# Attention in tiles of 64 queries by 192 keys, with its loads reordered and eight weight blocks split during it

### Which function is being tuned?

```python
def reference(...):
    # attention: q, k, v are (4, 8, 576, 64)
    scores = scale * np.matmul(q, k.transpose(0, 1, 3, 2))
    mask = (rel >= 0) & (rel < 128)
    scores = np.where(mask, scores + bias[None], -1000000000.0)
    attn = np.exp(scores - np.max(scores, axis=-1, keepdims=True))
    attn = attn / (np.sum(attn, axis=-1, keepdims=True) + 1e-09)
    x = rows_of(np.matmul(attn, v))                       # (2304, 512)
    # dense layer: w_in (512, 2048), w_out (2048, 512)
    h = x @ w_in
    g = np.where(h >= 1, h, np.where(h <= -1, 0.0, (h + 1) ** 2 / 4.0))
    x = g @ w_out
    # routed layer: rows with x @ w_skip > 0 go to the expert of their largest gate logit
    out = x.copy()
    out[do_compute] = xc + gate_w * (relu(xc @ w1[e]) @ w2[e])
```

### What was edited?

- Scores are computed for 64 queries and the 192 keys that they can see. Two groups of 64 queries fill the 128 partitions. Where the second head of a pair is concerned the keys are stored rotated by 64, which makes two matmuls out of one (three in the first tile). A stage has 12 score matmuls where it had 4.
- Six transposes per stage in place of eight; the product with the values is 16 matmuls of 64 columns in place of 8 of 128. A second copy of the values, offset by 64 rows, is loaded beside the first.
- Bias, exponentials and scaling work on 192 columns a head. The row sums are handled for each half tile.
- The result of the product is copied out one pass later, from one buffer of two banks in place of two of one.
- Eight weight blocks, one every third stage from stage 13, are split during attention by ScalarE (upper) and GpSimd (lower). None is left for the drain.
- The lower parts of the first chunk's activations come one stage after the upper parts, and the loads of queries, keys, values, bias and weights are put in another order.

```diff
-T_BACK, PV_BACK = 3, 4
-ORDER = (0, 2, 1, 3)
+T_BACK, PV_BACK, MIX_BACK = 3, 4, 5
 PZ = 4
 VR = 4
+HQ = P // 2
+KW = P + HQ
+QUADS = 4
+SIDE = (0, 1, 1, 0)
...
-        EARLY = {NG - 10: 0, NG - 8: 1, NG - 6: 2, NG - 4: 3}
-        DRAIN = range(4, 6)
-        DENSE_STEP = {f: range(6 + 3 * f, min(9 + 3 * f, 32)) for f in range(9)}
+        LOADED_AFTER = {4: (0, "in"), 8: (0, "out"), 9: (1, "in"), 10: (1, "out")}
+        EARLY = {13 + 3 * b: b for b in range(8)}
+        FIRST_SPLIT = NG - 5
+        DENSE_STEP = {f: range(8 + 3 * f, min(11 + 3 * f, 32)) for f in range(8)}
 ...
-            sp.dma_start(bias[:, :, 0, :], base_d).then_inc(s["base_in"], 16)
+            sp.dma_start(bias_edge[:, 0, 0:2, :], base_d[:, 0, :, :]).then_inc(s["base_first"], 16)
             load_q(0)
             load_k(0)
             load_q(1)
             load_k(1)
+            sp.dma_start(bias_late[:, :, 0:2, :], base_d[:, 2:4, :, :]).then_inc(s["base_rest"], 16)
+            sp.dma_start(bias_edge[:, 1, 0:2, :], base_d[:, 1, :, :]).then_inc(s["base_rest"], 16)
             sp.dma_start(cst[:, :], cst_d).then_inc(s["cst_in"], 16)
...
-            load_q(5)
-            load_k(5)
-            load_weights(0, "in")
-            load_values(4)
-            load_values(5)
-            load_weights(0, "out")
             load_q(6)
             load_k(6)
-            load_values(6)
-            load_weights(1, "in")
-            load_values(7)
-            load_values(8)
-            load_weights(1, "out")
-            for t in range(9, NT):
+            for t in range(4, NT):
+                load_shifted(t)
                 load_values(t)
...
-            pool.wait_ge(s["base_in"], 16)
-            for h in range(1, H):
-                nc.gpsimd.tensor_scalar(bias[:, :, h, :], bias[:, :, 0, :], 2.0 ** -h, 1.0, ALU.mult, ALU.mult).then_inc(s["bias_done"], 1)
-            def scale(t):
-                if t % PERIOD == SEAM + 1:
-                    for g in (2 * t, 2 * t + 1):
-                        pool.wait_ge(s["pt_done"], PAIRS * (g - PZ + 1))
-                        nc.gpsimd.memset(probs[:, g % PZ, :, 0:P // 2], 0.0).then_inc(s["edge_cleared"], 1)
-                pool.wait_ge(s["den_step"], 2 * t + 2)
-                for h in range(H):
-                    p = probs[:, (2 * t + h // HG) % PZ, h % HG, columns(t)]
-                    nc.gpsimd.tensor_scalar(p, p, rden[:, t % 2, h:h + 1], 1.0, ALU.mult, ALU.mult).then_inc(s["scaled"], 1)
-            for t in range(NT):
-                scale(t)
+            def slopes(t):
+                for h in range(2, H):
+                    nc.gpsimd.tensor_scalar(bias(t, h), bias(t, h % 2), 2.0 ** (h % 2 - h), 1.0, ALU.mult, ALU.mult).then_inc(s["bias_done"], 1)
+            def scale(g):
+                pool.wait_ge(s["den_step"], 2 * g + 2)
+                for h in range(HG):
+                    p = probs[:, g % PZ, h, :]
+                    nc.gpsimd.tensor_scalar(p, p, rden[:, g % PZ, h:h + 1], 1.0, ALU.mult, ALU.mult).then_inc(s["scaled"], 1)
+            pool.wait_ge(s["base_first"], 16)
+            slopes(0)
+            pool.wait_ge(s["base_rest"], 32)
+            slopes(1)
+            def w_lower(b):
+                raw, hi, lo = (w[:, b % 4, :] for w in weights(*SPLITS[b // 4]))
+                pool.wait_ge(s["w_hi"], b + 1)
+                nc.gpsimd.tensor_tensor(lo, raw, hi.bitcast(F32), ALU.subtract).then_inc(s["w_lo_early"], 1)
+            for g in range(NG):
+                scale(g)
+                if g in BIAS_AFTER:
+                    slopes(BIAS_AFTER[g])
+                if g in EARLY:
+                    w_lower(EARLY[g])
...
-            def exps(g, n):
-                t, h = g // 2, ORDER[n]
-                act.wait_ge(s["shifted"], HG * g + n + 1)
-                if n == 0 and g % 2 == 0:
-                    after(act, s["den_step"], 2 * (t - 1))
-                p, i = probs[:, g % PZ, h, columns(t)], HG * (g % 2) + h
+            def exps(g, h):
+                act.wait_ge(s["shifted"], HG * g + h + 1)
+                if h == 0:
+                    after(act, s["den_step"], 2 * (g - PZ + 1))
+                p = probs[:, g % PZ, h, :]
                 nc.scalar.activation(p, p, ACT.Exp, bias=nmax[:, g % PZ, h:h + 1], scale=-1.0,
-                                     accum_out=sums[:, t % 2, i:i + 1]).then_inc(s["exp_done"], 1)
+                                     accum_out=sums[:, g % PZ, h:h + 1]).then_inc(s["exp_done"], 1)
             def turned_out(g):
-                width = 2 * P * len(blocks(g // 2))
-                act.wait_ge(s["pt_done"], PAIRS * g + 1)
-                after(act, s["pv_done"], g - 1)
-                nc.scalar.activation(probsT[:, g % 2, 0, 0:width], TURN[0][:, 0:width], ACT.Copy).then_inc(s["pt_act"], 1)
+                act.wait_ge(s["pt_done"], 2 * g + 1)
+                after(act, s["pv_done"], QUADS * (g - 1))
+                nc.scalar.activation(probsT[:, g % 2, 0:HG * P], TURN[0][:, :], ACT.Copy).then_inc(s["pt_act"], 1)
             def attention(i):
                 g, turned = stage(i, 0), stage(i, T_BACK)
-                for n in range(HG):
+                for h in range(HG):
                     if g is not None:
-                        exps(g, n)
-                    if n == 0 and turned is not None:
+                        exps(g, h)
+                    if h == 0 and turned is not None:
                         turned_out(turned)
...
-                if i in (NG - 5, NG - 3):
-                    split_upper(0, (i - NG + 5) // 2)
-            for b in DRAIN:
-                w_upper(b)
+                if i in (FIRST_SPLIT, FIRST_SPLIT + 2):
+                    split_upper(0, (i - FIRST_SPLIT) // 2)
...
-            def shift(g, n):
-                t, h = g // 2, ORDER[n]
-                hh = HG * (g % 2) + h
-                kind = 1 if t % PERIOD == SEAM else 0
-                dve.wait_ge(s["scores_done"], HG * g + 3 + h % 2)
-                if g < 2:
-                    if n == 0 and g == 0:
-                        dve.wait_ge(s["base_in"], 16)
-                    after(dve, s["bias_done"], hh)
-                if n == 0:
-                    after(dve, s["pt_done"], PAIRS * (g - PZ + 1))
+            def shift(g, h):
+                t, hh = g // 2, HG * (g % 2) + h
+                if h == 0:
+                    dve.wait_ge(s["scores_done"], QUADS * (g + 1))
+                    after(dve, s["pt_done"], 2 * (g - PZ + 1))
+                if g == 0 and h == 0:
+                    dve.wait_ge(s["base_first"], 16)
+                if g == 2 and h == 0:
+                    dve.wait_ge(s["base_rest"], 32)
+                if t in BIAS_AT and hh > 1:
+                    dve.wait_ge(s["bias_done"], BIAS_AT[t] + hh - 1)
                 stand_alone(dve, s["dve_passed"])
-                cols = columns(t)
                 nc.vector.tensor_tensor_reduce(
-                    out=probs[:, g % PZ, h, cols], in0=SCORES[g % 2][h % 2][:, 2 * P * (h // 2) + cols.start:2 * P * (h // 2) + 2 * P],
-                    in1=bias[:, kind, hh, cols],
+                    out=probs[:, g % PZ, h, :], in0=SCORES[g % 2][h % 2][:, KW * (h // 2):KW * (h // 2) + KW], in1=bias(t, hh),
                     scale=-0.125, scalar=3.0e38, op0=ALU.add, op1=ALU.min,
                     accum_out=nmax[:, g % PZ, h:h + 1]).then_inc(s["shifted"], 1)
-            def denominators(t):
-                dve.wait_ge(s["exp_done"], H * (t + 1))
-                after(dve, s["scaled"], H * (t - 1))
-                link("den_step", 2 * t + 1, nc.vector.tensor_scalar(rsum[:, t % 2, :], sums[:, t % 2, :], 1e-9, None, ALU.add))
-                nc.vector.reciprocal(rden[:, t % 2, :], rsum[:, t % 2, :]).then_inc(s["den_step"], 1)
+            def denominators(g):
+                z = g % PZ
+                dve.wait_ge(s["exp_done"], HG * (g + 1))
+                after(dve, s["scaled"], HG * (g - PZ + 1))
+                link("den_step", 2 * g + 1, nc.vector.tensor_scalar(rsum[:, z, :], sums[:, z, :], 1e-9, None, ALU.add))
+                nc.vector.reciprocal(rden[:, z, :], rsum[:, z, :]).then_inc(s["den_step"], 1)
             def turned_out(g):
-                width = 2 * P * len(blocks(g // 2))
-                dve.wait_ge(s["pt_done"], PAIRS * g + 2)
-                after(dve, s["pv_done"], g - 1)
-                nc.vector.tensor_copy(probsT[:, g % 2, 1, 0:width], TURN[1][:, 0:width]).then_inc(s["pt_dve"], 1)
+                dve.wait_ge(s["pt_done"], 2 * g + 2)
+                after(dve, s["pv_done"], QUADS * (g - 1))
+                nc.vector.tensor_copy(probsT[:, g % 2, HG * P:HG * KW], TURN[1][:, 0:PAIRS * P]).then_inc(s["pt_dve"], 1)
             def mixed_out(g):
                 t, half = g // 2, g % 2
-                dve.wait_ge(s["pv_done"], g + 1)
+                dve.wait_ge(s["pv_done"], QUADS * (g + 1))
```

(209 more changed lines are left out.)

6 lines of the change are left out of this document (3 added, 3 removed).

### Where does the old version spend its time?

How to read it: one execution, slowest core, us unless ns; L and a number is a source line. 1 busy time by engine, 2 the same in 40 slices (tenths; PEclk the granted TensorE clock), 3 DMA queues, 4 the chain that set the end, 5 groups by cost and what they waited for, 6 DMA issues and landing times.

```text
span 548.2 us, 9666 instructions
## 1 busy us (share of the span) xinstructions
PE 517.3 (94%) x3169; PEld 452.5 (83%) x3169; DVE 367.5 (67%) x1015; ACT 226.4 (41%) x584; POOL 207.4 (38%) x273
## 2 busy tenths in 40 slices
PE   3899999778999999999999999999999999999994
PEld 3677777567898989999899989998999899999982
DVE  2888887774666238884488844888448884488842
ACT  3887886772754233223422234222342223422231
POOL 4655655342432213332433324333243332433222
PEclk9999999989799999999999999999999999999998
DMA  8598311100900011002100021000210002100021
GB/s 240 172 403 326 110 39 40 40 21 25 397 1 1 1 63 54 1 0 59 48 10 0 0 57 58 0 0 0 57 58 0 0 0 57 59 0 2 1 59 61
DMA packets 18500, 34.53 MB, mean 63 GB/s; under 512 B 2064, under 2 KB 6032, under 8 KB 18208
## 3 DMA queue, kind: packets, MB, share of 16 engines
q1 hardware_dynamic: 17952, 34.00, 18.6%
q0 software_dynamic: 512, 0.08, 0.1%
HBM read 25.34 MB, written 8.74 MB: 62 GB/s over the span
## 4 chain that ended last, share of the span: by engine, by line
PE 86%; ACT 5%; issue 3%; DVE 2%; POOL 2%; DMA 1%; SPq 0%; DVEq 0%; ACTq 0%
PE bank L1000 13%; PE bank L1002 12%; PE bank L1001 12%; PE bank L1089 12%; PE bank L1090 12%; PE bank L1088 12%; PE bank L1032 4%; PE bank L1049 4%; ACT probs L525 4%; PE bank L1019 4%; POOL probs L424 2%; DMA k_sb<-in_k 1%; ACT probsT L534 1%; ACT win_h L516 0%; ACT xt_h L550 0%
## 5 line engine op out<-in xcount | busy, mean ns | idle before, releaser
L434 POOL TENSOR_TENSOR g_l<-g_tmp,g_h 128x384 fp32r<-128x384 f32 x96 | 120.7, 1257 | 271.9 <-ACT g_h L583 258.5
L576 ACT ACTIVATE g_tmp<-g_tmp 128x384 f32<-128x384 f32 x96 | 50.3, 524 | 209.2 <-DVE g_tmp L832 209.2
L1000 PE MATMUL bank<-xt_h,win_h 128*128 128x384 f32 x384 | 130.6, 340 | 3.5 <-DVE g_tmp L837 3.5
L1002 PE MATMUL bank<-xt_h,win_l 128*128 128x384 f32 x384 | 130.2, 339 | 0.0
L1001 PE MATMUL bank<-xt_l,win_h 128*128 128x384 f32 x384 | 129.7, 338 | 0.0
L742 DVE CUSTOM_DVE_ANT_0 bank<-x_rows_sb,gates 128x512 f32<-128x512 f32 x135 | 123.9, 973 | 0.1
L1090 PE MATMUL bank<-wout_h,g_l 128*128 128x512 f32 x288 | 113.9, 395 | 0.0
L1089 PE MATMUL bank<-wout_l,g_h 128*128 128x512 f32 x288 | 113.7, 395 | 0.0
L1088 PE MATMUL bank<-wout_h,g_h 128*128 128x512 f32 x288 | 113.0, 392 | 0.0
L832 DVE TENSOR_SCALAR g_tmp<-bank 128x384 f32<-128x384 f32 x96 | 52.9, 552 | 67.7 <-PE bank L1002 66.2
L837 DVE TENSOR_TENSOR g_tmp<-bank,g_tmp 128x384 f32<-128x384 f32 x96 | 53.6, 558 | 52.8 <-ACT g_tmp L576 52.8
(11 more groups left out here) (67 smaller groups left out, 419.9 us busy)
## 6 DMA issues: line engine op xcount, KB each, us to landing
v_sb<-in_v SPq DMA_DIRECT2D x18, 256.0 KB, 3.1
out<-x_rows_sb SPq DMA_DIRECT2D x6, 768.0 KB, 3.7
win_raw<-in_w_in SPq DMA_DIRECT2D x4, 1024.0 KB, 10.8
wout_raw<-in_w_out SPq DMA_DIRECT2D x4, 1024.0 KB, 7.0
x_rows<-x_rows_sb SPq DMA_DIRECT2D x5, 769.5 KB, 5.5
q_sb<-in_q SPq DMA_DIRECT2D x2, 1536.0 KB, 8.6
k_sb<-in_k SPq DMA_DIRECT2D x2, 1536.0 KB, 12.0
gates<-in_gs_rows SPq DMA_DIRECT2D x3, 768.0 KB, 12.7
```

What stands on the lines that cost most here:

```text
L434: nc.gpsimd.tensor_tensor(g_l[:, f % 4, :], g_tmp[:, f % 2, :], g_h[:, f % 4, :].bitcast(F32), ALU.subtract).then_inc(s["g_lo"], 1)
L1000: pe.matmul(dst, ah, bh, start=(i == 0), stop=False)
L1002: last = pe.matmul(dst, al, bh, start=False, stop=end)
```

### How fast was the old version?

| what | value |
|---|---|
| median of three runs | 548.42 us |
| the profiled execution's own time | 549.84 us |
| its span | 548.2 us |
| TensorE busy with matmuls (PE) | 517.3 us, 94% |
| weight loads (PEld) | 452.5 us, 83% |
| VectorE (DVE) | 367.5 us, 67% |
| ScalarE (ACT) | 226.4 us, 41% |
| GpSimd (POOL) | 207.4 us, 38% |
| granted TensorE clock, mean | 0.986 |
| bias and maxima of one head, 128x256 (L685) | 0.398 us on VectorE |
| exponentials of one head, 128x256 (L525) | 0.481 us on ScalarE |
| scaling of one head, 128x256 (L424) | 0.467 us on GpSimd |

### Did it help?

Run time went down by 3.3%.

The changed kernel takes 530.95 us, the median of four runs (527.93 to 531.82), against 548.02 us before. The ratio is 0.967 with a 95% interval of 0.963 to 0.972, so it is faster by 17 us. The profiled execution has a span of 529.9 us where it was 548.2.

The account below looks back on a forecast made before the run. Attention was taken as bound by TensorE early and latency late; 12 us from late stages and 1.5 us from the drain made 13.5 us off 548.4, so 534.9 us, predicted as 535 with a range of 522 to 556 us.

Parts of the forecast that it names:

- scaling by half tiles: Late attention stages: scaling each half tile separately removes the 8.0 us that transposes wait in all for GpSimd's scaling.
- Attention is bound by TensorE early and by latency late: Attention: TensorE busy throughout 30 to 50 us at 2.96 us a stage; 4.1 us a stage from 90 to 130 us.
- About ten stages at 4.1 us go to 2.9 us: Late attention stages: the shorter stage time was to save 12 us.
- Its early weight blocks go to GpSimd: Late attention stages: VectorE's early weight blocks move to GpSimd, counted within the late stages' gain with no size of its own.
- The drain: From 130 to 140 us: an emptier drain gives 3.5 us at most, of which 1.5 was taken.
- The stage of "about 2.9 us": Attention on TensorE: scores 1.0 us, transposes 0.82 and product 1.1 make a stage of about 2.9 us, hardly less than before.
- The way to the other side: Attention: small matmuls cost 68 ns a record, a stage 4.6 us, ending at 564 us; slower by over 0.5% given 0.23.
- The dense layer stays as it is: Dense layer after attention: no change in its time was forecast.

### Why was the prediction right, and which terms were off?

The prediction was 535 us with a range of 522 to 556 us, and the kernel takes 530.95 us: direction and range hold, and the forecast gain was 13.5 us where 17 us came. That the sum came so near is in part luck: the term that it built on, scaling by half tiles, is worth 5.5 us alone and about 2 us beside the rest, and terms that were put too low made up for it.

The main cause is the new schedule of the weight and activation splits: eight weight blocks, one every third stage from stage 13, none left for the drain, and no lower part made by VectorE in the stage of its upper part. Put alone into the kernel before, it gives 536.77 us for 547.75, that is 11.0 us of the 17; taken alone out of the changed kernel, it gives 541.21 us for 530.95, that is 10.3 us. In the kernel before, VectorE made the lower part in the same stage in which ScalarE made the upper one. ScalarE comes to the upper part only behind the stage's exponentials, so VectorE stood at the head of its queue for 1.2 us a block (4.7 us for four) and 1.4 us per half of the activations (2.8 us for two), and the next stage's bias and maxima stood behind it. Those 7.5 us of waits are absent with the new schedule, and back (9.3 us) when it is undone in the changed kernel. The last seven attention stages, counted from the start of stage 28 to that of stage 35, take 27.8 us before and 21.4 us with the new schedule alone. Giving the early blocks' lower parts back to VectorE, but a stage behind the upper ones, took 531.99 us, which is not told apart from the changed kernel; so what pays is the schedule and not GpSimd. The schedule moves three things at once: the lower parts a stage back, the blocks to earlier stages, and the drain's blocks into attention. The traces show the first at work in the waits, but no run moves one of them alone, so their shares stay open.

Point by point:

- **"Attention is bound by TensorE early and by latency late" held.** With the old matmuls but scaling by half tiles and the new split schedule, the 90 to 110 us window passes 206 records for 159, and the kernel takes 534.48 us, 12.8 us off.
- **"About ten stages at 4.1 us go to 2.9 us" misread its rows and came near by compensation.** The windows from 90 to 130 us hold the drain and dense matmuls too: the last score starts at 116.6 us. By the starts of the scores only the last seven stages are slow, 3.97 us each. They go to 2.64 us, which is 9.3 us and not 12.
- **Scaling by half tiles "removes the 8.0 us" was mis-sized as a term.** The waits for GpSimd do vanish, but alone it gives 5.5 us (541.83 us), since late stages are still held up by the splits: 90 to 110 us passes 172 records where the new schedule alone passes 214. On top of the new split schedule it gives only about 2 us (536.77 to 534.48).
- **"Its early weight blocks go to GpSimd" was the right part of the change for a wrong reason.** The forecast put relief of VectorE's work first. The time was in VectorE's waits for ScalarE: with these blocks kept on VectorE, a stage behind ScalarE, the kernel took 531.99 us.
- **The drain was mis-sized.** The forecast took 1.5 us of 3.5 at most. From the last score to the dense layer's third step the kernel before needs 21.2 us and the changed one 16.7, which is 4.5 us. With the new split schedule alone it is 17.0 us.
- **The stage of "about 2.9 us" was mis-sized, and yet the sum suffered little.** TensorE needs 2.55 us: scores 0.73 us for the 1.0 estimated, products 1.01 for 1.1, transposes 0.81 for 0.82. At 0.55 us less than the 3.1 us before, 36 stages could save some 20 us. All that the changed kernel has beyond the two schedule steps (narrow matmuls, narrower bias, exponentials and scaling, the new load order, the single output buffer) brings 3.5 us (534.48 to 530.95).
- **Where the rest of those 20 us goes.** The comparison is with the kernel that has the old matmuls and both schedule steps. Stage 10 starts its scores at 32.6 us in the changed kernel and at 32.8 us in that one, so the first ten stages gain nothing. The other kernel's next 25 stages take 74.8 us, 2.99 us each, as some of them are narrower than the 3.1 us stage. The changed kernel takes 69.9 us for them, of which TensorE is idle for about 5 us: from 30 to 110 us it idles 5.2 us and in the other kernel 0.1 us. 4.0 us of it (read from 28 to 106 us) is in gaps of up to 1.1 us inside the scores and products for which the profile names no releaser. The last two of the 25 take 3.0 and 2.8 us; there ScalarE's exponentials lead the chain of waits. And TensorE's granted clock is 0.71 from 120 to 130 us after, and 1.00 in that kernel, so the first dense matmuls go at 0.32 us in place of 0.17, and the dense layer takes 2.3 us more.
- **The way to the other side did not come.** It charged small matmuls by the record, 68 ns each. In place of that a stage's 56 small records took 0.73 + 1.01 = 1.74 us, 31 ns each, in an order in which most neighbours in the queue use different parts of the array. With the same matmuls in an order that puts the same part in a row they take 1.10 + 1.31 = 2.41 us, 43 ns each; the stage takes 3.21 us and the kernel 547.90 us, so the whole gain is gone, though not the 564 us reached. The risk was real, and the order of the loops is what removed it.
- **"The dense layer stays as it is" held**: 410.4 us from its third step before and 410.0 us after. Both start it at a lowered clock (0.82 and 0.71 in one window of 10 us); with the new split schedule alone the clock stays at 1.00 and it takes 407.6 us.

Not settled: the narrow matmuls were not run apart from the narrower work of the other engines, the load order and the output buffer, so their 3.5 us has no shares. The gaps without a releaser were not isolated. The changed kernel has 4345 matmul instructions for 3169, and the two queues that carry instructions moved 0.59 MB for 0.44, so an instruction that comes late would fit the gaps; no run isolates it.

### What carries over to other kernels?

When one engine consumes what another makes behind its own stage's work, try letting it do so a stage later; the wait at the head of an in-order queue holds up all that stands behind it, and its row in the waits by line is worth more attention than the busy shares. Try spreading preparatory work over an earlier phase rather than putting it into that phase's last stages and its drain. Whether narrow matmuls pay can hang on their order in the queue (2.55 or 3.21 us a stage here, with the same matmuls), and they pay only as long as TensorE is what sets the stage's time.

### What was not expected of the hardware?

A tiny VectorE instruction can wait for a whole GpSimd block. The reciprocal's addition on 128x4 takes 0.17 us as a rule. Where GpSimd is at work on a block when the addition starts, it takes 0.62 to 1.00 us and ends 0.02 to 0.04 us behind the block. This holds for seven of the eight blocks that GpSimd splits during attention. Two of them after, VectorE's rows and then GpSimd's (start us, us, what):

```profile
91.36 0.83 DVE L716 TENSOR_SCALAR rsum<-sums 128x4 f32<-128x4 f32 x1
99.57 1.00 DVE L716 TENSOR_SCALAR rsum<-sums 128x4 f32<-128x4 f32 x1
...
90.88 1.28 POOL L448 TENSOR_TENSOR wout_l<-wout_raw,wout_h 128x512 fp32r<-128x512 f32 x1
99.27 1.27 POOL L448 TENSOR_TENSOR wout_l<-wout_raw,wout_h 128x512 fp32r<-128x512 f32 x1
```

The blocks end at 92.16 and 100.54 us, the additions at 92.19 and 100.57 us. With the lower parts on VectorE the longest of the 36 additions is 0.31 us. The Trainium skill, "SBUF — State Buffer", section "Who interferes with whom", says that VectorE and GpSimd share a pair of ports, and that between GpSimd and a VectorE instruction in a 2-port mode, which a `tensor_scalar` can enter, whoever issues first holds the pair for the whole instruction and the other is blocked. These rows agree, with waits that end with the block; no run shows the mode itself.

The clock was the other surprise. After, TensorE is busy for 6.90 us of the ten from 110 to 120 us, and from 120 to 130 us its granted clock averages 0.71, which mixes the two levels of 2.4 and 1.2 GHz. The kernel before plus both schedule steps is busy for 9.32 of the same ten and for 7.72 us of the next ten, and its clock stays at 1.00. The kernel before is busy for 7.08 us of the ten from 110 to 120 us and shows 0.85 from 120 to 130; it is busy for 6.52 us from 130 to 140 and shows 0.82 from 140 to 150. So part of what is won ahead of such a gap can be given back behind it: the changed kernel's dense layer takes 2.3 us more than that of the kernel whose clock stayed. The loss is not the same in every execution: the four runs of the changed kernel have mean clocks of 0.989 to 0.997, and the fastest, 527.93 us, is the one with 0.997.
